# Tap buffers of their own, operands handed over between stages, and the MLP stage without its loop

**Trace summary.** How to read it: one execution, slowest core, us unless ns; L and a number is a source line. 1 busy time by engine, 2 the same in 40 slices (tenths; PEclk the granted TensorE clock), 3 DMA queues, 4 the chain that set the end, 5 groups by cost and what they waited for, 6 DMA issues and landing times.

```text
span 3109.4 us, 57063 instructions
## 1 busy us (share of the span) xinstructions
PE 3016.2 (97%) x17392; PEld 2849.8 (92%) x17392; DVE 2485.9 (80%) x4461; ACT 1348.8 (43%) x2669; POOL 1639.2 (53%) x1537
## 2 busy tenths in 40 slices
PE   6888999999999999999999999999999999999999
PEld 4666589989888899999999999999999999999999
DVE  8888678788788887878878787877878787887877
ACT  2223366666666343334334333433433343334443
POOL 7888136766775654545454454545445454543221
PEclk9999999999999999999999999999999999999999
DMA  7776833332333665666666565666656566665442
GB/s 249 273 279 212 299 123 114 104 126 102 117 118 139 228 242 197 238 220 233 218 225 236 202 236 216 233 222 229 228 207 238 209 237 223 225 228 170 144 149 70
DMA packets 213486, 618.43 MB, mean 199 GB/s; under 512 B 20324, under 2 KB 61540, under 8 KB 211236
## 3 DMA queue, kind: packets, MB, share of 16 engines
q1 hardware_dynamic: 202692, 593.85, 54.2%
q10 hardware_dynamic: 10640, 22.71, 2.4%
HBM read 399.82 MB, written 216.66 MB: 198 GB/s over the span
## 4 chain that ended last, share of the span: by engine, by line
PE 73%; DVE 10%; POOLq 6%; issue 4%; ACT 3%; DVEq 2%; POOL 1%; ACTq 1%; DMA 1%; SPq 0%
PE banks L1854 64%; POOLq L1210 6%; PE banks L1665 4%; DVE hl L904 2%; DVE angle L926 2%; ACT un L1479 1%; PE banks L1768 1%; PE banks L1770 1%; PE banks L1787 1%; POOL head L1208 1%; DVEq L925 1%; DVE angle L923 1%; DVE stats L950 1%; ACT zsc L1454 1%; DVE ur L909 1%
## 5 line engine op out<-in xcount | busy, mean ns | idle before, releaser
L1854 PE MATMUL banks<-zh,wh 128*128 128x384 f32 x3828 | 1286.9, 336 | 8.5 <-DVE rbuf L1006 4.7
L1854 PE MATMUL banks<-zh,wl 128*128 128x384 f32 x3828 | 1280.3, 334 | 0.0
L1854 PE MATMUL banks<-zl,wh 128*128 128x384 f32 x3828 | 1279.5, 334 | 0.0
L1006 DVE TENSOR_TENSOR rbuf<-rbuf,banks 128x384 f32<-128x384 f32 x1161 | 642.6, 553 | 304.0 <-PE banks L1854 267.0
L1854 PEld LDWEIGHTS banks<-zh,wh 128*128 128x128 f32 x3828 | 719.3, 188 | 10.5 <-DVE wl L938 5.6
L1854 PEld LDWEIGHTS banks<-zl,wh 128*128 128x128 f32 x3828 | 719.5, 188 | 0.0
L1854 PEld LDWEIGHTS banks<-zh,wl 128*128 128x128 f32 x3828 | 718.9, 188 | 0.0
L1243 POOL TENSOR_TENSOR wsum<-wraw 128x384 f32<-128x384 f32 x176 | 178.8, 1016 | 1010.0 <-DVE wl L938 878.4
L1465 ACT ACTIVATE wh<-wsum 128x384 fp32r<-128x384 f32 x704 | 370.9, 527 | 692.7 <-PE banks L1854 684.4
L1465 ACT ACTIVATE wh<-wraw 128x384 fp32r<-128x384 f32 x528 | 278.6, 528 | 500.6 <-PE banks L1854 500.6
L938 DVE TENSOR_TENSOR wl<-wsum,wh 128x384 fp32r<-128x384 f32 x664 | 443.4, 668 | 29.4 <-ACT wh L1465 1.3
(11 more groups left out here) (158 smaller groups left out, 4304.4 us busy)
## 6 DMA issues: line engine op xcount, KB each, us to landing
wraw<-w_pairs SPq DMA_DIRECT2D x176, 768.0 KB, 6.8
rbuf<-y_scr SPq DMA_DIRECT2D x175, 768.0 KB, 5.8
y_scr<-rbuf SPq DMA_DIRECT2D x159, 768.0 KB, 4.0
xin<-x_pad SPq DMA_DIRECT2D x22, 1728.0 KB, 8.4
z_scr<-zsc SPq DMA_DIRECT2D x33, 768.0 KB, 4.3
zraw<-z_scr SPq DMA_DIRECT2D x33, 768.0 KB, 7.5
x_scr<-x1s SPq DMA_DIRECT2D x22, 576.0 KB, 3.0
mbuf<-m_scr SPq DMA_DIRECT2D x33, 384.0 KB, 3.3
```

Of the source, the lines that this page charges most:

```text
L1006: dve.tensor_tensor(part, part, dst(k, i), ALU.add).then_inc(r_done, 1)
L1854: last = pe.matmul(dst, l[w][:, q, :], r[par][:, operand, q, :], start=starts and q == 0 and t == 0, stop=q == 2 and t == 2, skip_group_ch ...
```

**Timings so far.**

| What | Value |
|---|---|
| Median of 3 runs | 3113.61 us (3111.31 to 3113.96) |
| The profiled execution's own time | 3111.19 us |
| Its span | 3109.4 us |
| PE busy | 3016.2 us, 97% |
| DVE busy | 2485.9 us, 80% |
| ACT busy | 1348.8 us, 43% |
| POOL busy | 1639.2 us, 53% |
| Mean granted clock of TensorE | 0.993 |

**Task.**

```python
# x [4, 4224, 192], weight_gen [4, 4224, 8, 7]; all float32
w = softmax(weight_gen, axis=-1)
x = sum_k w[..., k] * x_pad[:, s + k, head group]      # stage 1: 7 taps per head
X = np.fft.fft(np.fft.fft(x, axis=1), axis=2)           # stage 2: tokens, channels
u = x + X.real
un = (u - mean(u)) / sqrt(var(u) + 1e-6)
x = u + relu(un @ w_ch1) @ w_ch2                        # MLP, 192 -> 768 -> 192
theta = x @ w_theta                                     # stage 3
y = w_tok_r @ (x * cos(theta)) + w_tok_i @ (x * sin(theta))   # over 4224 tokens
u = x + y
return u + relu(u @ w_ch)
```

**Patch.** Each half gets a tap set of its own (`tap[h]`), so that the wait of `weigh` looks at the same half of the group before. ScalarE issues the exponentials of the next group ahead of the evacuation of `x1s`. The columns of `f_seq` are put in another order, `t_scr` becomes [33, 128, 768] to suit it, and a result is stored with one transfer in place of two. For group 0 of stage B the rows of the last three token blocks go from `tst` to `traw` directly. The rows of x1 for tiles 0 to 3 are loaded after the stores of groups 4, 7, 12 and 14, where they were loaded before those of groups 0, 1 and 2. The products that fill the wait between the stages are 26 and no longer 30. In stage C all tiles are written out, and the 21 operand pieces go one beside a tile, at k == 5 of tiles 9 to 15, 17 to 23 and 25 to 31.

```diff
-        tap = [alloc(A, f"tap{k}", ...) for k in range(1, K)]      (now the set of half 0)
+        tap_b = [alloc(A, f"tap_b{k}", [P, 2, 3, D]) for k in range(1, 4)]
...
+        tap_b += [alloc(Q, f"tap_b{k}", [P, 2, 3, D]) for k in range(4, 6)]
...
+        tap_b += [alloc(C, "tap_b6", [P, 2, 3, D])]
+        tap = (tap, tap_b)
...
+        Z_AT = (9, 17, 25)
-        def z_part(n, k):
-            if not isinstance(n, int) or not 24 <= n < NT - 1:
-                return None
-            t, second = divmod(n - 24, 3)
-            number = ({1: 0, 3: 1, 4: 2, 5: 3}, {1: 4, 3: 5, 5: 6}, {})[second].get(k)
-            return None if number is None else (t, number)
+        def z_next(n):
+            for k, first in enumerate(Z_AT):
+                if 0 <= n - first < STEPS:
+                    return k, n - first
+            return None
-        def run_c(step_of, eng, first):
-            for n in range(first, 5):
-                step_of(n, n)
-            with eng.Fori(0, 2) as i:
-                for k in range(8):
-                    step_of(8 * i + (5 + k), 5 + k)
-            for n in range(NT - 12, NT):
-                step_of(n, n)
+        def run_c(step_of, first):
+            for n in range(first, NT):
+                step_of(n, n)
...
+        def hand_over(eng, h, j):
+            n = 3 * (NG - 1) + j
+            first = 4 * n if n < NT - 1 else 2
+            eng.dma_start(traw[0][first:first + 2, :, 2 * h:2 * h + 2, :].rearrange("w i b d -> w i (b d)"),
+                          tst[h][0:8, j].rearrange("p b d -> p (b d)")).then_inc(b_in[0], 16)
...
+            sp.wait_ge(t_evac, 2 * NG - 1)
+            for j in range(3):
+                hand_over(sp, 0, j)
             sp.wait_ge(t_evac, 2 * NG)
+            for j in range(2):
+                hand_over(sp, 1, j)
             store_last(sp, 0, 2)
...
-                if g == 0:
-                    load_x1(0)
-                    load_x1(1)
-                if g == 1 or g == 2:
-                    load_x1(g + 1)
...
-                if g == 11:
+                if g == 13:
                     step_c(-1, -1)
                 store_b(g)
+                if g in (4, 7, 12, 14):
+                    load_x1((4, 7, 12, 14).index(g))
...
-                dst = tap[k - 1] if k else head[h]
+                dst = tap[h][k - 1] if k else head[h]
                 if not k:
                     wait(dve, sum_ready, 2 * g + h - 1)
-                elif not (isinstance(g, int) and 2 * g + h == 0):
-                    bg, bh = (g, 0) if h else (g - 1, 1)
-                    if k in HEAD_TAPS[bh]:
-                        dve.wait_ge(taps_added, heads(bg, bh) + HEAD_TAPS[bh].index(k) + 1)
+                elif not isinstance(g, int) or g > 0:
+                    if k in HEAD_TAPS[h]:
+                        dve.wait_ge(taps_added, heads(g - 1, h) + HEAD_TAPS[h].index(k) + 1)
...
-                    if z_part(n, k):
-                        t, number = z_part(n, k)
+                    if k == 5 and z_next(n):
+                        t, number = z_next(n)
                         low_z(t, 0, t, number)
...
+            def sum_of_z(t, j):      (one of the four sums of sum_z, GpSimd)
...
-                if z_first(n) is not None:
-                    sum_z(z_first(n))
+                if z_next(n) and z_next(n)[1] < 4:
+                    sum_of_z(*z_next(n))
...
             def step_a(g, first=False, more=True):
                 for h in range(2):
-                    evac_x(g, h)
                     if more:
                         exps(g + 1, h)
+                    evac_x(g, h)
...
-            for _ in range(30):
+            for _ in range(26):
                 pe.matmul(bank[7][:, 0:P], idn[:], idn[:], start=True, stop=True)
```

More of the change, by code:

```diff
@@ L71, in fourier_constants @@
     f_seq = np.concatenate([np.cos(ka), np.sin(kb)], axis=1)
+    f_seq = f_seq.reshape(P, 2, NGB, 4).transpose(0, 2, 1, 3).reshape(P, P)
     d = np.arange(D)[:, None]
@@ L131, in token_fourier_mixer @@
                         w_ch, out):
-    t_scr = nc.dram_tensor("t_scr", [2, NT, P // 2, BD], F32).ap()
+    t_scr = nc.dram_tensor("t_scr", [NT, P, BD], F32).ap()
     m_scr = nc.dram_tensor("m_scr", [NT, P, BD], F32).ap()
@@ L235, in token_fourier_mixer @@
         fall = alloc(C, "fall", [P, P // 2, 2 * P])
+        Q = ExitStack()
+        tap_b += [alloc(Q, f"tap_b{k}", [P, 2, 3, D]) for k in range(4, 6)]
+        Q.close()
         mst = [alloc(C, "mst0", [P, 4, B, D])]
@@ L332, in part_t @@
             if part == 2:
-                return (rows[2:4].rearrange("p i b d -> p i (b d)"), t_scr[:, NT - 1, 4 * g:4 * g + 4, :])
-            return (rows[part:P:4].rearrange("p i b d -> p i (b d)"), t_scr[part, 0:NT - 1, 4 * g:4 * g + 4, :])
+                return (rows[2:4].rearrange("p i b d -> p i (b d)"),
+                        t_scr[NT - 1, 8 * g:8 * g + 8, :].rearrange("(w i) x -> w i x", w=2))
+            return (rows[part:P:4].rearrange("p i b d -> p i (b d)"),
+                    t_scr[0:NT - 1, 8 * g + 4 * part:8 * g + 4 * part + 4, :])
         up_bank = (2, 3, 4, 5, 2, 3)
@@ L357, in live @@
             return not isinstance(m, int) or 0 <= m < NT
+        Z_AT = (9, 17, 25)
         def z_first(n):
-            return (n - 24) // 3 if isinstance(n, int) and n in (24, 27, 30) else None
-        def z_part(n, k):
-            if not isinstance(n, int) or not 24 <= n < NT - 1:
-                return None
-            t, second = divmod(n - 24, 3)
-            number = ({1: 0, 3: 1, 4: 2, 5: 3}, {1: 4, 3: 5, 5: 6}, {})[second].get(k)
-            return None if number is None else (t, number)
-        def run_c(step_of, eng, first):
-            for n in range(first, 5):
-                step_of(n, n)
-            with eng.Fori(0, 2) as i:
-                for k in range(8):
-                    step_of(8 * i + (5 + k), 5 + k)
-            for n in range(NT - 12, NT):
+            return Z_AT.index(n) if n in Z_AT else None
+        def z_next(n):
[5 more added lines that the diff above has]
+            for n in range(first, NT):
                 step_of(n, n)
@@ L472, in store_last, with loaded @@
         def store_last(eng, j0, j1):
[L473 to L476, removed]
+            eng.dma_start(t_scr[3 * (NG - 1) + j0:3 * (NG - 1) + j1, :, BH:2 * BH].rearrange("j p x -> p j x"),
+                          tst[1][:, j0:j1].rearrange("p j b d -> p j (b d)")).then_inc(t_out[1], 16)
+        def hand_over(eng, h, j):
[3 more added lines that the diff above has]
+                          tst[h][0:8, j].rearrange("p b d -> p (b d)")).then_inc(b_in[0], 16)
+        def loaded(g):
+            return 48 * (g // 4) + (16 * 8, 16 * 5, 16 * 3, 16 * 3)[g % 4]
         block = top.enter_context(nc.Block())
@@ L540, in _ @@
             for h in range(2):
-                sp.wait_ge(t_out[h], 32 * (NG - 1))
+                sp.wait_ge(t_out[h], 16 * (NG - 1))
             for g in range(2):
@@ L545, in _ @@
                     sp.dma_start(traw[g][w:P - 8:4].rearrange("p i b d -> p i (b d)"),
-                                 t_scr[w, 0:NT - 3, 4 * g:4 * g + 4, :]).then_inc(b_in[g], 16)
+                                 t_scr[0:NT - 3, 8 * g + 4 * w:8 * g + 4 * w + 4, :]).then_inc(b_in[g], 16)
+            sp.wait_ge(t_evac, 2 * NG - 1)
+            for j in range(3):
+                hand_over(sp, 0, j)
             sp.wait_ge(t_evac, 2 * NG)
+            for j in range(2):
+                hand_over(sp, 1, j)
             store_last(sp, 0, 2)
             for h in range(2):
[L550 to L556, removed]
+                sp.wait_ge(t_out[h], 16 * (NG + h))
+            for w in range(2):
+                sp.dma_start(traw[1][P - 8 + w:P:4].rearrange("p i b d -> p i (b d)"),
+                             t_scr[NT - 3:NT - 1, 8 + 4 * w:12 + 4 * w, :]).then_inc(b_in[1], 16)
+            into, rows = part_t(1, 2)
+            sp.dma_start(into, rows).then_inc(b_in[1], 16)
             for g in range(2, 4):
@@ L659, in _ @@
                     step_c(-2, -2)
-                if g == 11:
+                if g == 13:
                     step_c(-1, -1)
                 store_b(g)
-            run_c(step_c, sp, 0)
+                if g in (4, 7, 12, 14):
+                    load_x1((4, 7, 12, 14).index(g))
+            run_c(step_c, 0)
             sp.wait_ge(y_ready, 2 * NT)
@@ L798, in weigh @@
             def weigh(g, h, k):
-                dst = tap[k - 1] if k else head[h]
+                dst = tap[h][k - 1] if k else head[h]
                 if not k:
                     wait(dve, sum_ready, 2 * g + h - 1)
-                elif not (isinstance(g, int) and 2 * g + h == 0):
-                    bg, bh = (g, 0) if h else (g - 1, 1)
-                    if k in HEAD_TAPS[bh]:
-                        dve.wait_ge(taps_added, heads(bg, bh) + HEAD_TAPS[bh].index(k) + 1)
+                elif not isinstance(g, int) or g > 0:
+                    if k in HEAD_TAPS[h]:
```

(50 more changed lines are left out.)

**Predicted.** The prediction took GpSimd to set the attention stage's pace, nearly full DMA engines at the handover, and operand pieces on VectorE's chain in the MLP stage. Savings of 15 + 4 + 8 = 27 us gave 3086.5 us, range 3074 to 3101.

**Effect.** The kernel now needs 0.76% less time.

| What | Before | After |
|---|---|---|
| Median | 3112.46 us (3109.06 to 3113.96, 4 runs) | 3088.53 us (3086.8 to 3089.03, 4 runs) |
| Ratio to before, 95% interval | | 0.9924 [0.9908, 0.9940] |
| Span of the profiled execution | 3109.4 us | 3087.0 us |
| PE busy | 3016.2 us | 3016.3 us |
| DVE busy | 2485.9 us | 2482.6 us |

The engines' work is the same, so what went is waiting: the time in which TensorE is idle fell from 93.2 to 70.7 us (span less PE busy).

What follows compares the result with a forecast made beforehand.

Steps and rivals of the forecast that it cites:

- three terms: Savings predicted by place: attention stage 15 us, handover to the token transform 4 us, MLP stage 8 us; sum 27 us.
- the tap buffers 14 us: Attention stage: with a tap set per half, VectorE loses its 9.9 us wait for GpSimd, which allows 14 us.
- a little more: Attention stage: issuing the exponentials first trims VectorE's 4.8 us wait for ScalarE, adding slightly to the 14 us.
- 15 us: Attention stage: saving taken, between 18 us from GpSimd without its 13.0 us wait and VectorE's 14 us and a little more.
- some 4 us: Handover: group 0 skips a store of 4.04 us and a load of 2.88 us, so comes some 4 us earlier.
- the store of 10.23 us: Handover: one store holds the chain for 10.23 us; the row loads were to leave the way of the stores.
- the term of 4 us: Handover: whole saving taken, from group 0's shorter way and moved row loads, with DMA engines nearly full and bytes unchanged.
- 6 us for spreading the operand pieces: MLP stage: three bundled rounds cost 15 us; spread pieces cost 10 us without slack, nothing with some; 6 us saved.
- 2 us for the ends of the loop: MLP stage: 2 us saved for loop ends that go, making 8 us with the 6 us from the pieces.
- The way to the slower side: MLP split costs over 1 us in each of 21 steps; straight code and contention eat attention's gain: 3125 us; slower 0.03.

**Why the prediction was right, and where its parts were not.**

The prediction was 27 us less, 3086.5 us. Measured was 3088.53 us, 23.9 us less. Its three terms were 15, 4 and 8 us. The two traces show 10.6, 3.3 and 7.0 us.

**The main cause.** In the attention stage VectorE and GpSimd waited for each other in turn: GpSimd 13.0 us for VectorE's taps and VectorE 9.9 us for GpSimd, in 200 us. After the change GpSimd waits 6.7 us for taps and VectorE no more for GpSimd. The last result of that stage is written at 291.3 us and was at 301.9 us. These 10.6 us are the largest part of the gain. The prediction had this, and it had the right engine as the pace: GpSimd, whose additions take 2.63 us each before and after.

**The cause inside it was wrong.** The prediction gave the tap buffers 14 us and the earlier exponentials "a little more". With tap buffers of their own alone, the last result came 3.5 us earlier and the kernel took 3110.07 us, 3.2 us less than the kernel before beside it. With the exponentials issued first alone, it came 7.6 us earlier and the kernel took 3105.03 us, 8.2 us less. The step that failed took VectorE's 9.9 us of waiting for GpSimd as removable by itself. When only the buffers were doubled, VectorE's wait for the exponentials grew from 4.8 to 13.7 us, because ScalarE had them behind a copy that waits for TensorE, which waits for GpSimd's last addition. Two paths tied VectorE to GpSimd, and with the short one gone the long one held it nearly as much. That the term came out near is in part luck: the edit that was priced at next to nothing stood in the same change and brought most of it.

**The size of that term.** 15 us was mis-sized and measured 10.6 (over the kernels with this attention stage the last result comes 9.2 to 13.8 us earlier, and 15 lies outside). It counted GpSimd's wait for taps as going to zero, and it went from 13.0 to 6.7 us. VectorE now waits 10.5 us for the load of the weights, but that load is not what remains to be gained: loading them earlier took 3.9 us of this wait away and moved the end of the stage by 0.6 us only.

**The handover between the stages.** The prediction expected some 4 us from a store and a load taken out of the way, a gain from row loads that leave the way of the stores, and a loss to the nearly full DMA engines. The profile shows 3.3 us. With the store and the load put back, the first product came 1.8 us later behind the end of the attention stage. The prediction did not see that the products that fill the wait became the limit: with 14 of them in place of 26 the first product came 2.0 us sooner still. Loading the rows of x1 early again made the token transform 90.0 us long in place of 85.6 us in one trace. But the store of 10.23 us that the prediction put down to these loads did not go: the kernel after still has one of 9.41 us in its chain. Over several kernels, from the end of the attention stage to the end of the token transform, the whole change takes 5.2 us away in the mean. So the term of 4 us was about right. How it divides between the handover and the row loads is not shown, and neither is what the DMA engines took back.

**The MLP stage.** The prediction said 6 us for spreading the operand pieces (VectorE's and ScalarE's split of the first token operands) over the tiles and 2 us for the ends of the loop. With the tiles written out and the pieces left bundled, the stage became 2.2 us shorter, and the spreading brought the other 4.9 us. The reason held as well. Bundled, three pieces in a tile cost about 0.5 us each, and one in each round stalled for 2.2 us. Spread, each costs the 0.5 us by which 17.90 us exceeds the 17.34 to 17.44 us of a tile without one. The prediction had left open whether they would be free, and they are not, because they stand on VectorE's way to the next tile. Put at the end of the step, where VectorE waits anyway, they made the stage another 5.7 us shorter.

**The way to the slower side** that it named, over 1 us in each of 21 tiles, did not come. A piece beside a tile cost 0.5 us, and the work of the attention stage did not become slower for being denser (an addition 2.63 us before and after).

**What to carry to other kernels.**

When two engines wait for each other, list every path between them, also those through other engines, before pricing the removal of one: doubling the buffer brought 3.5 us, and moving one group of instructions in ScalarE's order 7.6 us, though the table of waits had 9.9 us for the first and 4.8 us for the second. Small pieces of extra work belong where their engine waits anyway, but look at what the neighbour engine does at that moment. When a wait between stages is shortened, shorten what was put there to fill it. And before a difference of 2 us is read from one pair of traces, look how far the same stage moves between kernels that do not change it.

**What the runs showed of the hardware.**

VectorE and GpSimd stopped each other when both worked on operands in SBUF. An operand piece is a subtraction of VectorE on 128x384 elements with both inputs in SBUF, and takes 0.55 us. The kernel before had one long piece in each of its three rounds (2.18, 2.20 and 2.20 us), beside a product of GpSimd on 128x768 elements. VectorE first and then GpSimd:

```profile
893.58 2.20 DVE L943 TENSOR_TENSOR zl<-zraw,zh 128x384 fp32r<-128x384 f32 x1
```

```profile
893.52 1.84 POOL L1262 TENSOR_TENSOR zsc<-UR,zsc 128x768 f32<-128x768 f32 x1
```

With the pieces at the end of the step in the kernel after, three that started 0.09, 0.44 and 0.79 us behind a GpSimd addition of 1.85 us took 2.18, 1.83 and 1.48 us. Each ended 0.42 us after the addition was over, and the one above 0.42 us after the product, however much of it they had met.

It works the other way round too. GpSimd's tiny steps on 128x4 elements take 0.20 us, and 0.94, 0.91 and 0.89 us while VectorE computes `angle` from 653.35 us in the kernel after:

```profile
652.73 0.20 POOL L1292 TENSOR_TENSOR newton<-newton,ve 128x4 f32<-128x4 f32 x1
...
653.43 0.94 POOL L1296 TENSOR_TENSOR rstd<-rstd,newton 128x4 f32<-128x4 f32 x1
654.51 0.91 POOL L1290 TENSOR_TENSOR newton<-rstd 128x4 f32<-128x4 f32 x1
655.56 0.89 POOL L1292 TENSOR_TENSOR newton<-newton,ve 128x4 f32<-128x4 f32 x1
```

So one waits until the whole instruction of the other is over. The Trainium skill says this on its page "SBUF — State Buffer", in the section "SBUF: two separate sides": the port pair of the two engines is locked for a whole instruction, and an instruction of VectorE with two SBUF inputs takes part in it against one of GpSimd that reads SBUF. Both inputs of the piece lie in SBUF, and the trace agrees: 2.18 us beside a GpSimd addition, 0.55 us without one.

Where VectorE has only one input in SBUF they did not stop each other. In the attention stage its products read one input from SBUF and one from PSUM. In the kernel after, from 60 to 260 us, VectorE is busy for 177.7 and GpSimd for 184.1 of 200 us, so they overlap for most of it, with 1.35 us a product and 2.63 us an addition as before the change.
